# A fused attention, Fourier mixer and MLP kernel: the last batch's transform placed inside the first MLP block, and a second PSUM bank for the first key transposes

## What was changed

- The transform of the last batch (`seq`, `channels`), with the last two `channels` of the batch before, is issued step by step between the steps of the first MLP block (`last_transform(j)` on TensorE, ScalarE and VectorE). The first two blocks are written out ahead of the loop.
- The three `flip`s of the first block move ahead, among the last tile's transposes and products, into PSUM bank 2.
- The hidden products use PSUM banks 0 and 1 in turn and not 0 to 3; the transform's last units use banks 2 to 4.
- Of the 16 pieces of the second weight, two are split by GpSimd during attention; ScalarE and VectorE split the other 14, one per step of the first block, where GpSimd did it. They are loaded in parts of 2, 6, 4 and 4 pieces with one transfer a piece.
- The key transposes of tiles 0 to 8 go to bank 5, and q's transposes and copies are issued earlier in each tile. ScalarE runs one Exp of one element before all else.
- Buffers move in SBUF to make room, and the attention output has one buffer a tile.

```diff
-            return nf - 6
+        def flip_at(nf, first=False):
+
+            return nf - 5 if first else nf - 6
+
+        def norm_steps(j, first):
+
+            if first:
+                return {8: (0, 1, 2), 9: (3,), 10: (5, 6, 7)}.get(j, ())
+            return (j - NORM_AT,) if 0 <= j - NORM_AT < 8 else ()
...
-        U_BANKS = [5 + u % 3 for u in range((NU + 2 * KT) * LAST)] + [2, 0, 1, 5, 6, 2, 3, 7, 5, 6, 4]
+        U_BANKS = [5 + u % 3 for u in range((NU + 2 * KT) * LAST - 4)] + [2 + u % 3 for u in range(NU + 2 * KT + 4)]
...
+        K_APART = 9
+
+        def k_bank(n):
+            return 5 if n < K_APART else 2
...
+        W2_PARTS = ((0, 2), (2, 8), (8, 12), (12, 16))
...
             store_u(LAST - 1, 0)
             sp.wait_ge(att_ready, TILES)
-            load_w2(sp, w2a, NF1 // 4, 3)
+            load_w2_part(sp, 1)
             store_u(LAST - 1, 1)
             store_u(LAST - 1, 2)
             sp.wait_ge(y_ready, NU * B)
-            for n in range(1, 3):
-                load_w2(sp, w2a, NF1 // 4, n)
+            for n in range(2, 4):
+                load_w2_part(sp, n)
             wait_stored(1)
...
                 if t in (2, 3) and b == 2:
-                    for j in range(2 * (t - 2), 2 * (t - 2) + 2):
-                        split_w2(j, NF1 // 4, 1)
+                    split_w2(t - 2, 0)
...
             even(LAST, 0)
             add_mirror(LAST - 1, 0)
             scatter(LAST - 1, 0)
+            pool.wait_ge(att_ready, TILES)
+            split_w1(4, NF1 // 4, NF1 // 4)
             add_dft(LAST - 1, 1)
             add_mirror(LAST - 1, 1)
             scatter(LAST - 1, 1)
+            split_w1(5, NF1 // 4, NF1 // 4)
             add_dft(LAST - 1, 2)
-            pool.wait_ge(att_ready, TILES)
-            for j in range(4, 6):
+            for j in range(6, 11):
                 split_w1(j, NF1 // 4, NF1 // 4)
             for j in range(2):
                 add_dft(LAST, j)
                 add_mirror(LAST, j)
                 scatter(LAST, j)
+                split_w1(11 + j, NF1 // 4, NF1 // 4)
             add_dft(LAST, 2)
...
                 src, done = ((q_in, q_flipped), (k_in, k_flipped))[half]
+                bank = (2, k_bank(n))[half]
                 if half == 0:
                     pe.wait_ge(qk_in[t], 32 * (b + 1))
+                    need(pe, q_copied, n)
+                    need(pe, k_copied, n if n > K_APART else 0)
+                elif bank == 2:
+                    pe.wait_ge(q_copied, n + 1)
+                    pe.wait_ge(k_copied, n)
+                else:
                     need(pe, k_copied, n)
-                else:
-                    need(pe, q_copied, n + 1)
                 stand_alone(pe)
                 for pair in range(H // 2):
-                    last = nc.tensor.transpose(ps[:, 2, P * pair:P * pair + rows],
+                    last = nc.tensor.transpose(ps[:, bank, P * pair:P * pair + rows],
...
                 if n + 1 < TILES:
                     scores(n + 1)
+                if n + 4 < TILES:
+                    transpose_qk(n + 4, 0)
                 if n >= 1:
                     values(n - 1)
+                if n == TILES - 1:
+                    flip(mC, 0, 0, 0, bank=2)
                 if t == 2 and b >= 1:
                     seq(b - 1, 1)
                 if t == 3 and b >= 1:
                     seq(b - 1, 3)
                 transpose_probs(n)
-                if n + 4 < TILES:
-                    transpose_qk(n + 4, 0)
                 if t == 0 and b >= 2:
                     channels(b - 2, 1)
                 if t == 1 and b >= 2:
...
                     channels(b - 1, 0)
                 if n + 4 < TILES:
                     transpose_qk(n + 4, 1)
+            flip(mC, 0, 0, 1, bank=2)
             channels(LAST - 1, 0)
+            flip(mC, 0, 0, 2, bank=2)
             values(TILES - 1)
-            channels(LAST - 1, 1)
-            channels(LAST - 1, 2)
-            def flip(m, turn, slot, s_, bank=4, banks=1):
-
-                src = un[:, s_ % 2, :] if m is mC else m["ub"][slot][:, s_, :]
-                if m is mC:
-                    pe.wait_ge(m["un_ready"], turn * 2 * SUB + slot * SUB + s_ + 1)
...
+            def last_transform(j):
+
+                if j == 0:
+                    pe.wait_ge(xs_ready, TILES)
+                if j < 2:
+                    channels(LAST - 1, j + 1)
+                elif j == 2:
+                    seq(LAST, 0)
+                    seq(LAST, 1)
+                elif j < 6:
+                    seq(LAST, j - 1)
+                elif j < 6 + KT:
+                    channels(LAST, j - 6)
...
-                    pe.wait_ge(m["h_lo"], turn * 2 * nf + n + 1)
+                    pe.wait_ge(m["h_lo"], turn * 2 * nf + n + 3)
...
+                def one(turn, slot, nxt, first=False):
                     for j in range(nf):
                         hidden(turn, slot, j)
                         if j >= 1:
                             output(turn, slot, j - 1)
-                        if nxt is not None and 0 <= j - flip_at(nf) < SUB:
-                            flip(m, *nxt, j - flip_at(nf))
+                        if first:
+                            last_transform(j)
+                        if nxt is not None and 0 <= j - flip_at(nf, first) < SUB:
+                            flip(m, *nxt, j - flip_at(nf, first))
                     output(turn, slot, nf - 1)
 
-                with pe.Fori(0, PAIRS - 1) as i:
+                if m is mC:
+                    one(0, 0, (0, 1), True)
+                    one(0, 1, (1, 0))
+                with pe.Fori(1 if m is mC else 0, PAIRS - 1) as i:
                     one(i, 0, (i, 1))
                     one(i, 1, (i + 1, 0))
                 one(PAIRS - 1, 0, (PAIRS - 1, 1))
                 one(PAIRS - 1, 1, None)
 
             pe.wait_ge(pT_copied, 2 * TILES)
-            pe.wait_ge(scores_masked, TILES)
-            for n in range(NU):
-                released(pe, LAST, n)
-                seq_part(LAST, n, (2, 1))
-            pe.wait_ge(xs_ready, TILES)
-            flip(mC, 0, 0, 0)
-            flip(mC, 0, 0, 1)
-            for n in range(NU):
-                seq_part(LAST, n, (0,))
-            flip(mC, 0, 0, 2)
-            for j in range(KT):
-                if j == 2:
-                    pe.wait_ge(mC["unT_lo"], SUB + 1)
-                channels(LAST, j)
-            pe.wait_ge(z_read, KT * LAST + 1)
-            mlp_products(mC, NF1, 0, (z_read, KT * B))
+            mlp_products(mC, NF1, 0, (z_read, KT * LAST - 2))
...
             act.wait_ge(cleared, 1)
+            act.activation(smax[:, 0, 0:1], smax[:, 0, 0:1], ACT.Exp)
...
             for n in range(TILES - 1):
                 b, t = divmod(n, NT)
-                copy_probs(n)
                 if n + 4 < TILES:
                     copy_q(n + 4)
+                copy_probs(n)
...
                 probs(n + 1)
+                if n == TILES - 2:
+                    deviation(0, 0)
...
+            flip_hi(act, mC, 0, 0, 0, bank=2)
             copy_probs(TILES - 1)
-            deviation(0, 0)
+            flip_hi(act, mC, 0, 0, 1, bank=2)
+            z_sine(LAST - 1, 0)
             eo_high(LAST, 2)
+            flip_hi(act, mC, 0, 0, 2, bank=2)
             eo_high(LAST, 1)
...
+            def split_high(j):
+
+                if j == 2:
+                    act.wait_ge(att_ready, TILES)
+                for n, (first, _) in enumerate(W2_PARTS):
+                    if j == first:
+                        act.wait_ge(w2_in[n], 16 * (W2_PARTS[n][1] - first))
+                if j >= 6:
+                    n, at = divmod(j - 6, NT)
+                    act.wait_ge(u_out[n][X_AT.index(at)], 2 * U_DMAS[X_AT.index(at)])
+                act.copy(w2h[:, j, :], w2_raw[:, j, :]).then_inc(w2_split, 1)
+
+            def last_transform(j):
+
+                if j < 2:
+                    z_sine(LAST - 1, j + 1)
+                if j == 0:
+                    eo_high(LAST, 0)
+                if j == 2:
+                    y_high(LAST, 0)
+                    y_high(LAST, 1)
+                elif 2 < j < 6:
+                    y_high(LAST, j - 1)
+                elif 6 <= j < 6 + KT:
+                    z_sine(LAST, j - 6)
+                if 1 <= j < NF1 - 1:
+                    split_high(j + 1)
...
             y_low(LAST - 1, 4)
-            prepare(0, 0, 3)
-            normalise(TILES - 2)
-            odd(LAST, 1)
             prepare(0, 0, 5)
             prepare(0, 0, 6)
             prepare(0, 0, 7)
+            normalise(TILES - 2)
+            flip_lo(mC, 0, 0, 0, bank=2)
+            normal(0, 0, 2)
+            odd(LAST, 1)
+            flip_lo(mC, 0, 0, 1, bank=2)
             eo_low(LAST, 2)
-            eo_low(LAST, 1)
             combine(LAST - 1, 0)
+            flip_lo(mC, 0, 0, 2, bank=2)
             normalise(TILES - 1)
             odd(LAST, 0)
-            combine(LAST - 1, 1)
```

(175 more changed lines are left out.)

35 lines of the change are left out of this document (8 added, 27 removed).

## The computation

```python
# attention: window of 64 keys, per batch and head
scores = np.matmul(q, k.transpose(0, 1, 3, 2)) / np.sqrt(64)
scores = np.where((rel >= 0) & (rel < 64), scores, -1e9)   # rel = query - key
attn = exp(scores - max) / sum
x = np.matmul(attn, v)                                     # as (4, 576, 512)
# Fourier mixer and first MLP
X = np.fft.fft(np.fft.fft(x, axis=1), axis=2)
u = x + np.real(X)
un = (u - mean(u)) / np.sqrt(var(u) + 1e-6)
x = u + np.maximum(un @ w_ch1, 0.0) @ w_ch2
# second mixer and MLP
h = np.maximum(x.transpose(0, 2, 1) @ w_tok1, 0.0) @ w_tok2
u = x + h.transpose(0, 2, 1)
out = u + np.maximum(u @ moe2_w_ch1, 0.0) @ moe2_w_ch2
```

## Baseline

| | |
|---|---|
| time before, median of 3 runs (lowest to highest) | 973.44 us (972.12 to 975.45) |
| the profiled execution: its time, its span | 975.06 us, 973.1 us |
| mean granted TensorE clock, share of full | 0.983 |
| TensorE (PE) busy | 924.9 us (95%) |
| weight loads (PEld) | 825.7 us (85%) |
| VectorE (DVE) busy | 317.5 us (33%) |
| ScalarE (ACT) busy | 225.4 us (23%) |
| GpSimd (POOL) busy | 192.1 us (20%) |

### Profiler output for the unedited kernel

How to read it: one execution, slowest core, us unless ns; L and a number is a source line. 1 busy time by engine, 2 the same in 40 slices (tenths; PEclk the granted TensorE clock), 3 DMA queues, 4 the chain that set the end, 5 groups by cost and what they waited for, 6 DMA issues and landing times.

```text
span 973.1 us, 14684 instructions
## 1 busy us (share of the span) xinstructions
PE 924.9 (95%) x5744; PEld 825.7 (85%) x5744; DVE 317.5 (33%) x565; ACT 225.4 (23%) x528; POOL 192.1 (20%) x220
## 2 busy tenths in 40 slices
PE   4778987999999999999999999999999999999997
PEld 3667876899999998998999998878999999999996
DVE  1588686323223122222222232542221221121211
ACT  2767763211111111111111111221111111111110
POOL 0445655498300000000000395000000000000000
PEclk9999997799999999999999999999999999999999
DMA  9998627310200200100100544862010201010000
GB/s 201 237 209 195 157 72 206 122 63 22 73 21 1 65 0 0 65 0 0 65 1 3 182 130 135 255 220 71 1 66 1 65 0 65 0 65 1 33 1 33
DMA packets 113030, 75.39 MB, mean 77 GB/s; under 512 B 75536, under 2 KB 90576, under 8 KB 112980
## 3 DMA queue, kind: packets, MB, share of 16 engines
q1 hardware_dynamic: 112340, 72.58, 27.5%
q0 software_dynamic: 640, 2.10, 0.6%
HBM read 55.78 MB, written 18.88 MB: 77 GB/s over the span
## 4 chain that ended last, share of the span: by engine, by line
PE 89%; DMA 3%; issue 2%; DVE 2%; ACT 2%; SPq 1%; DVEq 0%; ACTq 0%
PE ps L627 27%; PE ps L629 26%; PE ps L628 26%; PE ps L670 2%; PE ps L647 2%; PE ps L694 2%; PE ps L786 2%; PE ps L681 1%; DMA yd<-x_out 1%; DMA u_out<-yd 1%; ACT pT L945 1%; DMA ubE<-u_out 1%; DVE xdl L898 0%; DMA mask<-in_mask 0%; SPq L431 0%
## 5 line engine op out<-in xcount | busy, mean ns | idle before, releaser
L1275 DVE SCALAR_TENSOR_TENSOR hl<-ps,hh 128x384 fp32r<-128x384 f32 x168 | 93.7, 558 | 452.4 <-ACT hh L1031 452.4
L627 PE MATMUL ps<-unh,w1h 128*128 128x384 f32 x672 | 228.9, 341 | 0.0
L629 PE MATMUL ps<-unh,w1l 128*128 128x384 f32 x672 | 226.5, 337 | 0.0
L628 PE MATMUL ps<-unl,w1h 128*128 128x384 f32 x672 | 225.7, 336 | 0.0
L1031 ACT ACTIVATE hh<-ps 128x384 fp32r<-128x384 f32 x168 | 82.7, 492 | 538.8 <-PE ps L629 538.8
L629 PE MATMUL ps<-w2h,hl 128*128 128x512 f32 x504 | 199.2, 395 | 0.0
L628 PE MATMUL ps<-w2l,hh 128*128 128x512 f32 x504 | 198.9, 395 | 0.0
L627 PE MATMUL ps<-w2h,hh 128*128 128x512 f32 x504 | 195.9, 389 | 0.0
L627 PEld LDWEIGHTS ps<-unh,w1h 128*128 128x128 f32 x672 | 126.3, 188 | 6.1 <-DVE unl L1215 0.4
L628 PEld LDWEIGHTS ps<-unl,w1h 128*128 128x128 f32 x672 | 126.3, 188 | 5.4
L629 PEld LDWEIGHTS ps<-unh,w1l 128*128 128x128 f32 x672 | 126.1, 188 | 0.0
(11 more groups left out here) (116 smaller groups left out, 902.3 us busy)
## 6 DMA issues: line engine op xcount, KB each, us to landing
v_in<-in_v SPq DMA_DIRECT2D x28, 256.0 KB, 4.7
w_raw<-in_moe_w_ch SPq DMA_DIRECT2D x28, 256.0 KB, 4.7
xt<-x_out SPq DMA_DIRECT2D x20, 256.0 KB, 3.5
ub<-u_mid SPq DMA_DIRECT2D x6, 768.0 KB, 4.8
x_out<-ub SPq DMA_DIRECT2D x6, 768.0 KB, 3.5
q_in<-in_q SPq DMA_DIRECT2D x16, 256.0 KB, 4.5
k_in<-in_k SPq DMA_DIRECT2D x16, 256.0 KB, 5.3
w_raw<-in_moe_w_ch SPq DMA_DIRECT2D x4, 1024.0 KB, 6.4
```

What stands on the lines that cost most here:

```text
L627: mm(out_, lhs[0], rhs[0], start=first, stop=False)
L628: mm(out_, lhs[0], rhs[1], start=False, stop=False)
L629: return mm(out_, lhs[1], rhs[0], start=False, stop=last)
L1275: nc.vector.scalar_tensor_tensor(hl_[:, j % 2, :], ps[:, j % 4, 0:BLK], 0.0, hh_[:, j % 2, :].bitcast(F32), ALU.max, ALU.subtract)\
```

## Forecast, written ahead of the run

The prediction took TensorE, where the change acts, as bound first by ScalarE and VectorE, then by its own clock. 973.4 - 4.8 (transform moved) - 1.5 (attention) = 967.1 us; it predicted 967.0 us, range 960.5 to 974.0.

## On the chip

Run time went down by 0.55%.

| | before | changed |
|---|---|---|
| median of 13 runs each (lowest to highest) | 973.26 us (966.35 to 977.87) | 967.22 us (965.09 to 970.79) |
| ratio to the kernel before, 95% interval | | 0.9945 (0.9924 to 0.9966) |
| the profiled execution: time, span | 975.06 us, 973.1 us | 965.91 us, 964.1 us |
| mean granted clock | 0.983 | 0.994 |
| PE, DVE, ACT, POOL busy | 924.9, 317.5, 225.4, 192.1 us | 920.3, 327.0, 233.6, 170.5 us |

The change gains 6.0 us by the medians, 3.3 to 7.4 us by the interval of the ratio. Two executions in a much slower state (1529.28 us of the kernel before, 1136.49 us of one experiment's kernel) are left out of all medians, ranges and ratios.

The account below looks back on a forecast made before the run.

Parts of the forecast that it names:

- Moving the last batch's transform into the first block lets the block start at about 165 us: Between attention and first MLP block: the first product, at 190.61 us before, was estimated to start 25.6 us earlier.
- The transform comes back as 16.8 us inside the block: First MLP block: moved `channels` and `seq` work, priced at full clock as 6.4, 4.3 and 6.1 us, returns there.
- The low clock reaches 8 us into the block and costs 4 us: First MLP block: TensorE gaps between 152 and 165 us bring the 0.50 clock, cutting the 8.8 us gain to 4.8.
- The attention edits give 1.5 us: Start of attention: table load leaves the chain, q and k transposes stop waiting for each other; 1.5 us counted.
- up to 4 us: Start of attention: largest gain for the first score, counted as 1.5 us since loads near saturation and ScalarE pace later tiles.
- The sum, 967.0 us: Whole kernel: 973.4 less 4.8 and 1.5 gives 967.1 us, predicted as 967.0; faster by over 0.3% had chance 0.70.
- The strongest way to the other side, a low clock for over 20 us into the block,: First MLP block: low clock costs 10 us and, with a late first flip, ends at 975 us; slower had chance 0.12.

## Review

### Why the prediction was right, and which of its terms were not

The main cause of the gain is TensorE's granted clock. Between attention and the first MLP block the kernel before left TensorE idle for 4.4 us, the clock fell to 0.50 (1.2 GHz) and in the profiled execution stayed there for 23 us after TensorE had started again, 20 of them busy. The changed kernel does the same work at 1.00, but for 3.5 us. With the gaps of the kernel before filled by 49 matmuls that nobody reads, and nothing moved, the clock stayed at 1.00, the stretch from the last scores to the first block product fell from 47.0 to 38.7 us, and the kernel took 967.06 us, as the changed one does (967.22). Overlap by itself gives little: TensorE's idle time in that stretch went only from 8.4 us (47.0 less 38.7 busy) to 6.2 us (20.4 less 14.2 busy).

The runs that have no trace say the same. In 16 executions of the kernel before, the time falls as the mean clock rises, from 979.6 us at 0.980 to 966.2 us at 0.998. The 24 us at 0.50 in its trace (159.1 to 183.0 us) take 0.012 from the mean, so an execution with a mean above 0.988 can't have had them all: that is so in the six fastest of the 16, and the four fastest (0.996 to 0.998) had some 8 us at 0.50 at most, by the same working. These four took 966.2 to 968.9 us, as the changed kernel does. The kernel before is thus as fast by itself whenever it keeps its clock. In the traces of the changed kernel and of two variants of it, one without the attention edits and one with a part of them, the low clock in this place was over 3.2 to 3.5 us after TensorE had started again.

**Moving the last batch's transform into the first block lets the block start at about 165 us.** Right: it started at 165.66 us (190.61 before), and with this part of the change alone at 165.8 us.

**The transform comes back as 16.8 us inside the block.** Right: from its first product to the start of the flip in its twelfth step the block takes 65.65 us; before it took 48.7 us with a flip of 0.47 us more. The difference is 17.4 us, and TensorE is busy throughout. The 0.6 us more are in the 45 `seq` matmuls of the transform: priced at half of the 0.27 us that they take at the low clock, they start 0.15 us apart at full clock. VectorE and ScalarE had the room; their extra splits left TensorE no idle time.

**The low clock reaches 8 us into the block and costs 4 us.** Wrong: this is the step that failed. The prediction took the earlier start, 25.6 us, less the 16.8 us that come back, as a gain of 8.8 us, and this cost from it, which left 4.8 us. In the profiled execution the clock was low from 157 to 160.5 us only, ahead of the block, and took nothing from it. The mistake behind it was in how the 8.8 us were read. They were counted as overlap, and the clock as a loss on top, although most of the 8.8 us was the clock's: the transform's old place ran at half clock, and its 16.8 us were priced at full clock. The traces show 9.2 us in this stretch, not 4.8.

**The attention edits give 1.5 us.** Not shown as they stand, since they hold a gain and a loss. Alone, they measured a ratio of 0.9978 (0.9944 to 1.0011), and without them the changed kernel took 967.2 us, as with them. The second scores start 3.3 us earlier (20.45 us for 23.75), but the last ones no earlier (145.29 us for 143.59, where 143.6 to 147.1 us was seen with the attention of before). From tile 9 on q and k share a bank again, and q's transposes, now issued earlier, wait for ScalarE's copy of k, 4.0 us in four waits. With q's transposes and copies back in their old place for those tiles these waits are gone and the kernel took 963.13 us, 4.1 us less than the changed kernel and 4.1 us less than the one without any attention edit. So the edits of the first nine tiles are worth 4 us, as much as the "up to 4 us" that the prediction had cut to 1.5, and those of the later tiles lose it again.

**The sum, 967.0 us.** The measured 967.22 us agrees closely, and that is luck: a clock cost of 4 us that the traces don't show and an attention gain of 1.5 us that didn't come out stood against a time before that is itself not one value. The profiled pair has 9.2 us from the stretch, 1.7 us lost in attention and 1.5 us gained later; the medians have 6.0 us. The median of before is over executions that keep the clock and others that lose it, and the profiled one lost it for 24 us; the start of the last scores (3.5 us) and the time after the first block (2.4 us) vary beside that.

**The strongest way to the other side, a low clock for over 20 us into the block,** didn't happen in the profiled execution of any of the three kernels with the woven transform, which all went into the block at full clock. Of the executions without a trace it can't be told: the changed kernel took 965.1 to 970.8 us at mean clocks of 0.994 down to 0.981, and where the clock was low in the slower ones isn't shown.

The Trainium skill, on the page "TensorE: Matmul & The Clock Gate", section "Loop structure matters more than you think", advises keeping matmuls back to back, since a long wait between them (there for a DMA) makes the engine run cold. The run with the gaps filled agrees, with waits for VectorE in place of a DMA: the stretch was 8.3 us shorter with gaps of 4.4, 1.35 and 1.5 us filled.

### What to carry to other kernels

A stretch in which TensorE is full may still run at half speed: read the granted clock beside the busy share before pricing what a move will gain, and price the work that stays at the clock that it will have. When a gap stands in front of such a stretch, filling it with throwaway matmuls tells how much of the time is the clock's. Where a kernel's time varies from run to run, set its times beside their mean clocks before taking one trace as the kernel. Issuing the transposes earlier paid here in the tiles in which q and k have a bank each; where they share one again, the old order was better by 4.1 us.

### What the runs showed of the hardware that was not expected

In every profiled execution with a gap of 4.4 to 4.8 us the granted clock went to 0.50 within the gap or at its end, and how long it stayed there after TensorE had started again differed widely: 3.5 us in the changed kernel, in which TensorE ran only transposes until 0.2 us before the clock was back; 5.5 us with 128-row matmuls back to back; 9.3 us with 65-row ones for 6.6 us and 128-row `channels` behind them; and 23 us in the kernel before, although 11.8 us in the middle of it had no gap at all (165.31 to 177.09 us). The same 23 us were seen in the trace of the kernel with the attention edits alone. It isn't a constant of the kernel either: six of 16 executions of the kernel before had a mean clock above what 24 us at 0.50 allow. What decides is open.

A load of ScalarE's table for Sqrt took 1.28 us, and the Sqrt behind it started 0.02 us later (153.14 + 1.28 to 154.44 us).
